# Attention scores from stacked high and low key rows, in four full-row products

**Profiler page.** The page is one execution under the profiler, slowest core; times in us unless marked ns, Lnnn a source line. Parts: engine busy times, 40 slices in busy tenths (PEclk is TensorE's granted clock), DMA queues, the critical chain, the costliest instruction groups (busy, mean ns, idle before and its releaser), DMA issues.

```text
span 1291.8 us, 24219 instructions
## 1 busy us (share of the span) xinstructions
PE 1206.7 (93%) x8548; PEld 1076.2 (83%) x8548; DVE 903.2 (70%) x1995; ACT 708.3 (55%) x1469; POOL 640.6 (50%) x610
## 2 busy tenths in 40 slices
PE   4565699999999999999999999999979999998998
PEld 3555699999799899889999979989867888887886
DVE  5999999989898898888898998700543543335400
ACT  4767776666677666677666666622113333333332
POOL 3666654444445445454444444422115677676833
PEclk8877899999999999999999999999979999998999
DMA  4322211411231221131141022034155045454100
GB/s 124 84 74 54 73 28 45 110 32 25 73 93 28 72 72 38 40 97 44 24 121 37 16 68 73 14 90 156 50 175 174 25 171 177 173 175 157 37 13 12
DMA packets 151283, 101.46 MB, mean 79 GB/s; under 512 B 81597, under 2 KB 130749, under 8 KB 151168
## 3 DMA queue, kind: packets, MB, share of 16 engines
q1 hardware_dynamic: 144544, 83.93, 22.5%
q0 software_dynamic: 4000, 11.28, 2.5%
q10 hardware_dynamic: 2624, 4.72, 1.0%
HBM read 90.46 MB, written 11.27 MB: 79 GB/s over the span
## 4 chain that ended last, share of the span: by engine, by line
PE 84%; DVE 2%; POOL 1%; issue 1%; ACT 0%; DVEq 0%; POOLq 0%; SPq 0%
PE mB L1246 24%; PE mB L1259 14%; PE sB L1293 7%; PE sB L1460 7%; PE mB L1460 6%; PE oB L1316 6%; PE tB L1348 6%; PE mB L1465 3%; PE sB L1465 3%; PE tB L1500 2%; PE oB L1332 1%; PE mB L1269 1%; PE tB L1209 1%; DVE e_lo L859 1%; PE oB L1452 1%
## 5 line engine op out<-in xcount | busy, mean ns | idle before, releaser
L813 DVE MAX8 top<-work 128x8 f32<-128x576 f32 x432 | 304.2, 746 | 0.0
L640 POOL TENSOR_TENSOR score<-score,under 128x576 f32<-128x576 f32 x144 | 185.4, 1287 | 233.5 <-ACT under L1084 233.3
L1246 PE MATMUL mB<-x_hi,w_hi 128*128 128x256 f32 (+1 forms) x768 | 234.2, 305 | 0.0
L1246 PE MATMUL mB<-x_hi,w_lo 128*128 128x256 f32 (+1 forms) x768 | 227.2, 296 | 0.0
L1246 PE MATMUL mB<-x_lo,w_hi 128*128 128x256 f32 (+1 forms) x768 | 227.1, 296 | 0.0
L825 DVE MATCH_REPLACE8 work<-top,work 128x576 f32<-128x576 f32 x288 | 211.8, 743 | 0.0
L1259 PE MATMUL mB<-hT,wo 128*128 128x256 f32 (+1 forms) x768 | 195.2, 406 | 0.0
L1259 PEld LDWEIGHTS mB<-hT,wo 128*128 128x128 f32 x768 | 142.0, 190 | 35.3 <-issue 0.2
L858 DVE CAST e_hi<-e_raw 128x4096 fp32r<-128x4096 f32 x16 | 48.3, 3016 | 163.0 <-SPq L606 115.9
L813 DVE MAX8 top<-score 128x8 f32<-128x576 f32 x144 | 105.9, 751 | 71.0 <-ACT score L1067 71.0
L662 POOL TENSOR_TENSOR hT<-hT,b_sb 128x256 f32<-128x256 f32 (+1 forms) x96 | 78.9, 822 | 138.3 <-ACT b_sb L1032 136.9
(11 more groups left out here) (172 smaller groups left out, 2447.6 us busy)
## 6 DMA issues: line engine op xcount, KB each, us to landing
e_raw<-in_moe_w_dram SPq DMA_DIRECT2D x16, 2048.0 KB, 12.0
wo<-in_moe_w_out_dram SPq DMA_DIRECT2D x32, 768.0 KB, 4.9
vsb<-in_v_dram SPq DMA_DIRECT2D x64, 128.0 KB, 2.6
kraw<-in_k_dram SPq DMA_DIRECT2D x32, 128.0 KB, 2.6
qraw<-in_q_dram SPq DMA_DIRECT2D x64, 64.0 KB, 2.1
rows_dram<-yrow ACTq DMA_DIRECT2D x15, 256.0 KB, 2.0
hT<-in_moe_w_a_dram SPq DMA_DIRECT2D x12, 256.0 KB, 2.9
hT<-in_moe_w_b_dram SPq DMA_DIRECT2D x12, 256.0 KB, 2.8
```

Of the source, the lines that this page charges most:

```text
L640: pool.tensor_tensor(score[:, m % RING, 0:S], score[:, m % RING, 0:S], under[:, :], ALU.subtract).then_inc(masked, 1)
L813: ins = dve.max(best8, src)
L1246: ins = pe.matmul(bank[:, 0:size], ww[:, w, kk, at], x[:, kk, 0:size], start=n == 0, stop=n == 3 * KD - 1)
```

**Old kernel.**

| what | before |
|---|---|
| time, median of 3 runs | 1292.69 us |
| profiled execution: its own time, its span | 1293.98 us, 1291.8 us |
| PE busy, of the span | 1206.7 us, 93% |
| DVE busy | 903.2 us, 70% |
| ACT busy | 708.3 us, 55% |
| POOL busy | 640.6 us, 50% |
| chain that ended last, by engine | PE 84%, DVE 2%, POOL 1% |
| of it the scores, PE sB L1293 | 7% |
| L1293, MATMUL sB<-k_hi,q_hi | 288 instructions, 352 ns mean |
| L1067, ACT COPY score<-sB | 144 instructions, 638 ns mean |

**Reference program.**

```python
scores = scale * np.matmul(q, k.transpose(0, 1, 3, 2))
kth = np.partition(scores, -top_k, axis=-1)[..., -top_k:-top_k + 1]
scores = np.where(scores >= kth, scores, -1000000000.0)
attn = softmax(scores)
x = (attn @ v).transpose(0, 2, 1, 3).reshape(B * S, H * D)
x = ((x @ w_a) * (x @ w_b)) @ w_out
out[mask_e] = gate_w * (np.maximum(x[mask_e] @ w1[e], 0.0) @ w2[e])   # e = argmax(x @ w_gate)
```

**Modification.** Keys lie in `keys[:, pair, head]`: the high part of a head in that head's own 64 rows, and its low part in the other 64. Queries lie in `q_both` (the high part in both halves of the rows) and `q_low` (the low part in the head's rows, zeros in the others). A bank's scores of one head are two products: `q_both` against the stacked keys gives high by high plus high by low, and `q_low` against them gives low by high. A tile is four products in place of six; the mixed tile, whose columns belong to two heads, is eight in place of six. ScalarE copies a piece of keys in full in two copies that cross the halves, and rounded in four (each head to both halves); before, it was one and one. A piece of queries has its full copy as before, and twice as many places (four for two, six for four) for the rounded copies. GpSimd subtracts a piece of keys in two operations of 64 rows, in place, where it was one of 128 rows; the drains around its operations now also stand at the keys. The opening memsets on VectorE are 7 where there were 12, and `top` has two buffers in place of six.

```diff
-        q_hi = sb1("q_hi", [P, 2 * HEADS_REST * P], F32R)
-        q_lo = sb1("q_lo", [P, 2 * HEADS_REST * P], F32R)
-        k_hi = sb1("k_hi", [P, PAIRS, S], F32R)
-        k_lo = sb1("k_lo", [P, PAIRS, S], F32R)
+        q_both = sb1("q_both", [P, 2, 2 * WIDEST + REST], F32R)
+        q_low = sb1("q_low", [P, 2, 2 * WIDEST + REST], F32R)
+        keys = sb1("keys", [P, PAIRS, 2, S], F32R)
...
-        top = sb1("top", [P, RING, TOP_K])
+        top = sb1("top", [P, 2, TOP_K])
...
+        ROWS = (slice(0, D), slice(D, P))
+        ZERO = slice(WIDEST, WIDEST + REST)
+        MIX_AT = (slice(2 * P, WIDEST + REST), slice(WIDEST, WIDEST + 2 * REST))
+        MAIN_AT = (0, WIDEST + 2 * REST)
+
+        def query_cols(what):
+            main = [(a, slice(0, 2 * P), slice(MAIN_AT[a], MAIN_AT[a] + 2 * P)) for a in range(2)]
+            if what[2] < PAIRS:
+                return main
+            return [(0, slice(0, WIDEST), slice(0, WIDEST)), main[1],
+                    (1, slice(2 * P, WIDEST), slice(WIDEST + REST, WIDEST + 2 * REST))]
+
+        def high_parts(what):
+            if what[0] == "k":
+                _, _, p, i = what
+                cols = slice(i * 2 * P, i * 2 * P + width(what))
+                return [(ROWS[a], slice(0, width(what)), keys[to, p, a, cols])
+                        for a in range(2) for to in (ROWS[1 - a], ROWS[a])]
+            return [(ROWS[a], src, q_both[to, what[2] % 2, at]) for a, src, at in query_cols(what) for to in ROWS]
+
+        def low_parts(what):
+            if what[0] == "k":
+                _, _, p, i = what
+                cols = slice(i * 2 * P, i * 2 * P + width(what))
+                return [(ROWS[1 - a], slice(0, width(what)), keys[ROWS[1 - a], p, a, cols], keys[ROWS[1 - a], p, a, cols])
+                        for a in range(2)]
+            return [(ROWS[a], src, q_both[ROWS[a], what[2] % 2, at], q_low[ROWS[a], what[2] % 2, at])
+                    for a, src, at in query_cols(what)]
...
             def lower_qk(what):
...
-                for rows, cols, hi, lo in qk_parts(what):
-                    if what[0] == "q":
-                        pool.drain()
-                    full = qk_full[rows, nth(what) % 2, cols]
-                    pool.tensor_tensor(lo, chunked(full) if what[0] == "q" else full, hi.bitcast(F32), ALU.subtract
+                for rows, src, hi, lo in low_parts(what):
+                    pool.drain()
+                    pool.tensor_tensor(lo, qk_full[rows, nth(what) % 2, src], hi.bitcast(F32), ALU.subtract
                                        ).then_inc(qk_low, 1)
-                if what[0] == "q":
-                    pool.drain()
+                pool.drain()
...
             def copy_qk(what):
...
-                act.copy(qk_full[:, n % 2, 0:width(what)], src[:, 0:width(what)]).then_inc(qk_whole, 1)
-                for rows, cols, hi, _ in qk_parts(what):
-                    act.copy(hi, chunked(src[rows, cols]) if what[0] == "q" else src[rows, cols]
-                             ).then_inc(qk_copied, 1)
+                if what[0] == "k":
+                    for a in range(2):
+                        act.copy(qk_full[ROWS[1 - a], n % 2, 0:width(what)], src[ROWS[a], 0:width(what)]
+                                 ).then_inc(qk_whole, 1)
+                else:
+                    act.copy(qk_full[:, n % 2, 0:width(what)], src[:, 0:width(what)]).then_inc(qk_whole, 1)
+                for rows, cols, hi in high_parts(what):
+                    act.copy(hi, src[rows, cols]).then_inc(qk_copied, 1)
...
-                        at = slice(q_at(m), q_at(m) + P)
+                        group, cols = q_cols(m)
+                        heads = [(TILE[m] % 2, cols)]
+                        if TILE[m] == MIXED:
+                            heads = list(enumerate(MIX_AT))
                         for c in range(2):
-                            for step, (qx, kx) in enumerate(((q_hi, k_hi), (q_hi, k_lo), (q_lo, k_hi))):
-                                ins = pe.matmul(sB[:, c, 0:CH], qx[:, at], kx[:, u % PAIRS, c * CH:(c + 1) * CH],
-                                                start=step == 0, stop=step == 2)
+                            n = 0
+                            for qx in (q_both, q_low):
+                                for a, at in heads:
+                                    ins = pe.matmul(sB[:, c, 0:CH], qx[:, group, at],
+                                                    keys[:, u % PAIRS, a, c * CH:(c + 1) * CH],
+                                                    start=n == 0, stop=n == 2 * len(heads) - 1)
+                                    n += 1
                         ins.then_inc(scores_done, 1)
```

More of the change, by code:

```diff
@@ L366, in qk_parts @@
-            return parts
+                cols = slice(i * 2 * P, i * 2 * P + width(what))
[10 more added lines that the diff above has]
+                    for a, src, at in query_cols(what)]
@@ L368, in width @@
         def width(what):
             return 2 * P if what[0] == "q" and what[2] < PAIRS else WIDEST if what[0] == "q" else min(2 * P, S - what[3] * 2 * P)
-        PARTS_BY = [0]
+        COPIED_BY, LOW_BY = [0], [0]
         for what in ORDER:
[L373 to L380, removed]
+            COPIED_BY.append(COPIED_BY[-1] + len(high_parts(what)))
+            LOW_BY.append(LOW_BY[-1] + len(low_parts(what)))
@@ L382, in stage, with copied_through, low_through @@
+        def copied_through(what):
+            return COPIED_BY[nth(what) + 1]
+        def low_through(what):
+            return LOW_BY[nth(what) + 1]
         def stage(g, s, lag):
@@ L409, in spread_at, with q_cols @@
             return None
-        def q_at(m):
-            return (UNIT[m] % 2 * HEADS_REST + TILE[m] % HEADS_FIRST + (HEADS_FIRST if TILE[m] == MIXED else 0)) * P
+        def q_cols(m):
+            at = MAIN_AT[TILE[m] % 2] + TILE[m] % HEADS_FIRST // 2 * P
+            return UNIT[m] % 2, slice(at, at + P)
         def young(u):
@@ L467, in program @@
         X_SLOT = (BEGIN[PAIRS] + LAG_X, LAG_X - 1)
-        INITS = 12
+        INITS = 7
         block = ctx.enter_context(nc.Block())
@@ L576, in batch @@
                         if s == 12 and g == 0:
-                            zero = 2 * HEADS_FIRST * P // 2 + REST
                             sp.dma_start(rows_dram[0:1, :].rearrange("o (a c) -> (o a) c", c=REST),
-                                         q_lo[0:DM // REST, zero:zero + REST].bitcast(F32)).then_inc(zero_out, 16)
+                                         q_low[0:DM // REST, 0, ZERO].bitcast(F32)).then_inc(zero_out, 16)
                     if g == 0 and STAGES <= s + 4 < PIECES:
@@ L618, in lower_qk @@
             def lower_qk(what):
-                pool.wait_ge(qk_copied, parts_through(what))
-                for rows, cols, hi, lo in qk_parts(what):
-                    if what[0] == "q":
-                        pool.drain()
-                    full = qk_full[rows, nth(what) % 2, cols]
-                    pool.tensor_tensor(lo, chunked(full) if what[0] == "q" else full, hi.bitcast(F32), ALU.subtract
+                pool.wait_ge(qk_copied, copied_through(what))
+                for rows, src, hi, lo in low_parts(what):
+                    pool.drain()
+                    pool.tensor_tensor(lo, qk_full[rows, nth(what) % 2, src], hi.bitcast(F32), ALU.subtract
                                        ).then_inc(qk_low, 1)
-                if what[0] == "q":
-                    pool.drain()
+                pool.drain()
             pool.wait_ge(dve_init, INITS)
@@ L772, in _ @@
         def _(dve):
[L773 to L779, removed]
+            for a in range(2):
+                cols = slice(a * WIDEST, WIDEST + REST + a * WIDEST)
+                dve.memset(q_low[ROWS[1 - a], :, cols].bitcast(F32), 0.0).then_inc(dve_init, 1)
+            dve.memset(q_both[:, :, ZERO].bitcast(F32), 0.0).then_inc(dve_init, 1)
             dve.memset(score[:, :, S:KT * P], 0.0).then_inc(dve_init, 1)
@@ L805, in search @@
                 src = score[:, r, 0:S] if i == 0 else work[:, u, :]
-                best8 = top[:, r, 8 * i:8 * i + 8]
+                best8 = top[:, u, 8 * i:8 * i + 8]
                 def find():
@@ L818, in take @@
                     if i == 0:
-                        dve.tensor_scalar(negm[:, r:r + 1], top[:, r, 0:1], -SCALE, None, ALU.mult
+                        dve.tensor_scalar(negm[:, r:r + 1], top[:, u, 0:1], -SCALE, None, ALU.mult
                                           ).then_inc(top_ready, 1)
                     if 8 * (i + 1) == TOP_K:
-                        dve.tensor_scalar(edge[:, r:r + 1], top[:, r, TOP_K - 1:TOP_K], STEEP, None, ALU.mult
+                        dve.tensor_scalar(edge[:, r:r + 1], top[:, u, TOP_K - 1:TOP_K], STEEP, None, ALU.mult
                                           ).then_inc(edge_ready, 1)
@@ L1008, in copy_qk @@
                 if n >= 2:
-                    act.wait_ge(qk_low, PARTS_BY[n - 1])
```

(27 more changed lines are left out.)

**Forecast.** The prediction took VectorE to bound attention to about 200 us and TensorE from there to about 840 us. It summed 1292.7 - 22.4 (products) + 3 (opening) + 3 (waits) to about 1276.5, predicting 1277 us, range 1267 to 1288.

**Outcome.** Change in run time: +0.46%.

The changed kernel takes 1298.76 us (median of 5 runs, 1297.96 to 1298.97) where the kernel before takes 1292.58 us (median of 5): the ratio is 1.0046, with a 95% interval of 1.0033 to 1.0059. It is 6.2 us slower, where 16 us faster was forecast. The profiled execution took 1297.96 us, with a span of 1296.1 us.

The account below looks back on a forecast made before the run.

Parts of the forecast that it names:

- What bounds, and the products' gain: Last three batches, bound by TensorE: 96 ordinary tiles lose two products, 12 mixed gain two, 0.133 us each: 22.4 us off.
- VectorE's free time: From about 200 to 840 us: some 5 of every 50 us free, enough for about 60 us of TensorE savings.
- The opening: Before the first tile: added ScalarE copies of three key pieces and one query piece, hidden by nothing, delay it about 3 us.
- I give 3 us for banks and transposes that TensorE then waits for: Later stretch: ScalarE rises from 34 to about 38 busy of 50 us, making TensorE wait 3 us in all.
- That VectorE's bound hides the copies of the first batch: To about 200 us VectorE bounds; fewer products bring nothing, and copies are priced only in the opening, about 3 us.
- The strongest way to the other side: ScalarE's queue: copies ahead of exponential and MLP bank emptying could lose 45 us, giving about 1315 us; slower 0.09.

Follow-up runs that it names:

- 1285.6 us: Kernel with single copies, plus the added copies put back as useless copies at the end of ScalarE's slot: 1285.56 us, ratio 0.9944.

**Why the prediction was wrong.**

**The main cause.** The changed kernel is slower because the copies that ScalarE makes twice, some 90 us of its time, cost the kernel 28.9 us, more than the 22.6 us that fewer products bring. With each part copied once in place of twice and the four products kept (they then read data without the keys' low parts), the kernel took 1269.8 us; with all copies and the four products 1298.8 us; with all copies and six products 1317.9 us; before, 1292.4 us. In the traces of the kernels with single and with doubled copies, the second is 28.0 us later at the last tile of the attention, by the times at which the tiles' scores are copied: 13.7 from the first batch, 6.2 from each of the next two, 1.8 from the fourth.

**What bounds, and the products' gain: right.** The prediction took TensorE for the bound of the last three batches, VectorE for that of the first, and priced a product at 0.133 us, 22.4 us in all. With the copies single again TensorE has no gap in those batches, each of the second and third is 7.3 us shorter, and the kernel gained 22.6 us. The first batch gained next to nothing, as said: the second begins at 194.6 us in place of 195.1. VectorE's free time held, as said: 15 of 205 us of a batch were left.

**The opening: the right mechanism, a size too small.** The prediction put the first tile off by about 3 us, from two copies that start 0.27 us apart. Those were a copy of 128 rows and its successor. The copies that the change adds are of 64 rows, and four of them, of 256 columns, take 1.54 us, 0.385 us each; that two such copies take 0.76 us stood in the rows of the kernel before. The first tile came 4.9 us later, and with single copies in the opening alone the kernel took 1293.7 us, 5.1 us less. The Trainium skill, "ScalarE: Activation LUTs", section "What ACT_TABLE_LOAD costs", gives 186 ns and 0.833 ns an element for an instruction with immediate scale and bias, and an overlap of about 93 ns for back-to-back instructions, so an estimate of 306 ns from start to start at 256 elements. The trace has 270 ns behind a copy of 128 rows that lasts 370 ns, which agrees with the overlap, and 385 ns behind one of 64 rows, which doesn't; the measurement decides.

**"I give 3 us for banks and transposes that TensorE then waits for": this is the step that failed.** It was read off a mean: ScalarE busy 34 of 50 us, rising to 38 (it came to 39.5). Room in the mean isn't room in the slot, the stretch in which one tile's work is done. A wide piece of keys brings its six copies, 2.30 us of them, into one slot of about 6 us, and two wide pieces and a narrow one come in slots close together. ScalarE then has no gap over two slots, and the exponential, for which TensorE's transposes wait, and the emptying of the MLP's banks stand behind the copies. In the last three batches this cost 14.3 us, not 3. 11.2 of these are TensorE standing still in 15 waits, every one of which ends when an exponential (13) or the emptying of a bank (2) is over. The rest shows as longer busy time for the same work, in the third batch 206.3 us in place of 205.0; why is not shown. With as many copies of the same rows and widths, which nobody reads, put at the end of the slot behind what TensorE waits for, the three batches lost 3.4 us and not 14.3. So the place had three quarters of it.

**That VectorE's bound hides the copies of the first batch: wrong as well, and not priced at all.** The prediction took VectorE for the bound up to 200 us and put nothing for copies behind the opening. The scores of the first batch lost another 7.7 us there against single copies. Its keys for three more pairs are turned in the first twelve slots, where ScalarE also rounds the MLP's weights, and ScalarE is busy 42 of 50 us from 50 to 100 us, where it was 37. With single copies in the whole first batch, opening included, the kernel took 1288.8 us, 10.0 less than with doubled ones. Copies at the end of the slot gave back only 1.9 us of this batch behind its opening; there it is for the most part ScalarE's time itself. VectorE hid some of it: from 14 to 200 us it was busy 175.0 us where it was 181.4, so it lost 6.4 us, opening included, while the scores lost 13. They ran less far ahead of the search, which had begun on all 36 tiles when the second batch's first scores were copied, before on 34. From 150 to 200 us TensorE, which has the MLP there as well, was busy 42.2 us in place of 49.4. That this work then falls into the stretch that TensorE bounds is a reading of these numbers and not tested by itself.

**The strongest way to the other side came in part.** The prediction named it: copies ahead of the exponential and of the emptying of the banks, 45 us lost if two thirds of the added time came through, and gave 0.09 to slower. Against the kernel with single copies 94.7 us were added, and 28.9 came through, under a third; by the order in the queue it was about 11 us in the last three batches. To lose, the change needed only a quarter, and that was never set against the chance. By the times at which scores are copied, the sum would have been 1292.6 - 22.6 + 6.0 (opening) + 7.7 (rest of the first batch) + 14.3 (the other three) = 1298.0 us.

**What to carry to other kernels.**

Work that leaves the engine at the bound pays as the rows say, and the cost is decided on the engine to which the price is moved: look at it slot by slot, in the slots into which the new work falls, at what stands behind it in that queue and who waits for that. Of work in one queue, put last what nobody waits for soon: here as many copies at the end of the slot cost 3.4 us in place of 14.3. Those were copies that nobody reads; how late the real ones may stand, which the next turning and the subtraction wait for, wasn't tried. And count the pieces, not only the elements: here one copy of 128 rows takes 0.37 us and two of 64 rows 0.76.

**What was not expected of the hardware.**

A ScalarE copy behind one of 128 rows started 0.27 us after it (256 columns, 0.37 us long), but behind one of 64 rows 0.385 us after it: the short overlap was missing. The copy of 128 columns at 585.49 us, behind four of 64 rows that began at 583.92 and took 1.54, shows it too. Crossing the halves isn't the reason: two copies of 64 rows took 0.76 us in the kernel before as well, where none crosses. Why isn't known from these runs.

TensorE's clock fell for a short while behind some of its waits. In the changed kernel TensorE stood still for 2.3 us before 194.49 us, for an exponential that ScalarE began at 193.52, behind six copies of a piece of keys. Then 36 of the MLP's products took 5.81 us, as the chain shows, where the same number took 4.32 us in the chain of the kernel before:

```profile
193.34 1.15 issue
194.49 0.74 PE tB L1363 x5
195.23 0.22 PE tB L1217 x2
195.44 5.81 PE mB L1254 x36
```

From 196 to 198 us the granted clock, the last number but two of a window's row, was 0.50, the level of 1.2 GHz:

```profile
196.00:198.00 2.00, 2.00 (x12) 2.00 (x11) 2.00 (x5) 1.90 (x5) 1.55 (x2) 0.50 0.00 0
```

It cost 1.5 us, and it came again in other runs with doubled copies. Such a stretch lies behind a wait of 1.3 us for the emptying of a bank, which ends at 375 us in the run with the opening single, at 370 and at 582 us in that with the first batch single, and at 603 us in that with six products. The first of these:

```profile
376.00:378.00 2.00, 2.00 (x13) 1.72 (x13) 1.97 (x6) 0.94 (x2) 0.71 (x1) 0.59 0.25 92
```

The batches with such a stretch are 1.2 to 1.6 us longer than those of the same code without one (212.7 to 212.8 us in place of 211.2 to 211.5, and 218.4 in place of 217.1 with six products), which accounts for the steps in the experiments above. In the changed kernel itself two waits of 1.3 us, which end at 381 and 593 us, passed with the clock at 1.00. In the kernel before and in the two that took 1269.8 and 1285.6 us it stayed at 1.00 from 208 us to the end of the attention. What decides whether a wait brings such a stretch, these runs don't show.
